# Loading x in two partition ranges, with other shapes for some warm-up matmuls, in a fused FFT filter and two-block MLP kernel

**Profile.** The page is one execution under the profiler, slowest core; times in us unless marked ns, Lnnn a source line. Parts: engine busy times, 40 slices in busy tenths (PEclk is TensorE's granted clock), DMA queues, the critical chain, the costliest instruction groups (busy, mean ns, idle before and its releaser), DMA issues.

```text
span 1402.1 us, 21932 instructions
## 1 busy us (share of the span) xinstructions
PE 1304.6 (93%) x7948; PEld 1226.3 (87%) x7948; DVE 700.7 (50%) x1157; ACT 569.2 (41%) x1147; POOL 141.2 (10%) x146
## 2 busy tenths in 40 slices
PE   4444879999999999999999999999999999999998
PEld 1101428999999999999999999999999999999998
DVE  0001686554544455545445446655555555555554
ACT  0001454333333333333333335555545554555454
POOL 0000346111011111111011102000000000000000
PEclk9999999999999999999999999999999999999999
DMA  1116995000000000000000100000000000000000
GB/s 49 53 54 194 262 307 176 12 12 12 1 12 11 11 11 11 11 11 11 5 6 0 60 1 1 12 12 12 12 11 11 11 11 11 11 11 11 11 12 23
DMA packets 33978, 51.77 MB, mean 37 GB/s; under 512 B 3632, under 2 KB 27568, under 8 KB 33680
## 3 DMA queue, kind: packets, MB, share of 16 engines
q1 hardware_dynamic: 33936, 51.22, 12.0%
HBM read 32.46 MB, written 18.74 MB: 37 GB/s over the span
## 4 chain that ended last, share of the span: by engine, by line
PE 86%; SPq 8%; DMA 3%; DVE 2%; ACT 1%; POOL 0%; issue 0%; ACTq 0%; DVEq 0%
PE bank L415 21%; PE bank L416 20%; PE bank L417 20%; SPq L242 7%; PE bank L503 7%; PE bank L502 6%; PE bank L504 6%; PE bank L397 2%; DMA m_ring<-per_j 1%; PE bank L359 1%; PE bank L384 1%; DMA by_r<-u_ring 1%; PE bank L369 1%; DMA v<-by_r 1%; SPq L243 1%; SPq L244 0%
## 5 line engine op out<-in xcount | busy, mean ns | idle before, releaser
L774 DVE TENSOR_TENSOR h<-bank,act 128x376 f32<-128x376 f32 x192 | 104.6, 545 | 305.4 <-PE bank L417 297.2
L800 DVE SCALAR_TENSOR_TENSOR h<-act,sc 128x376 f32<-128x376 f32 x256 | 159.6, 624 | 195.2 <-ACT act L617 189.9
L571 ACT ACTIVATE act<-bank 128x376 f32<-128x376 f32 x192 | 93.1, 485 | 370.1 <-PE bank L417 370.0
L617 ACT ACTIVATE act<-bank 128x376 f32<-128x376 f32 x256 | 124.6, 487 | 226.8 <-PE bank L417 226.2
L503 PE MATMUL bank<-out_lo,h_hi 128*128 128x256 f32 (+1 forms) x768 | 216.0, 281 | 0.0
L502 PE MATMUL bank<-out_hi,h_hi 128*128 128x256 f32 (+1 forms) x768 | 215.2, 280 | 0.0
L504 PE MATMUL bank<-out_hi,h_lo 128*128 128x256 f32 (+1 forms) x768 | 215.2, 280 | 0.0
L415 PE MATMUL bank<-xn_hi,in_hi 128*128 128x376 f32 x512 | 171.3, 335 | 0.2 <-issue 0.2
L416 PE MATMUL bank<-xn_lo,in_hi 128*128 128x376 f32 x512 | 170.9, 334 | 0.0
L417 PE MATMUL bank<-xn_hi,in_lo 128*128 128x376 f32 x512 | 170.5, 333 | 0.0
L806 DVE SCALAR_TENSOR_TENSOR h_lo<-h,bi,h_hi 128x376 fp32r<-128x376 f32 x256 | 157.6, 616 | 0.2 <-ACT h_hi L626 0.2
(11 more groups left out here) (87 smaller groups left out, 2202.5 us busy)
## 6 DMA issues: line engine op xcount, KB each, us to landing
by_r<-u_ring SPq DMA_DIRECT2D x32, 192.0 KB, 3.5
v<-by_r SPq DMA_DIRECT2D x12, 512.0 KB, 11.1
z_ring<-by_j SPq DMA_DIRECT2D x16, 384.0 KB, 3.5
x_all<-x SPq DMA_DIRECT2D x16, 376.0 KB
by_j<-v SPq DMA_DIRECT2D x22, 256.0 KB, 5.6
out<-staged SPq DMA_DIRECT2D x32, 128.0 KB, 2.1
f_ring<-filt SPq DMA_DIRECT2D x12, 256.0 KB, 5.5
in_raw<-w_in SPq DMA_DIRECT2D x1, 2048.0 KB, 14.7
```

The lines of the kernel that those rows point to most:

```text
L617: nc.scalar.activation(act[:, c % 2], bank[c % 4][:, 0:TILE], ACT.Relu).then_inc(relu_done, 1)
L774: nc.vector.tensor_tensor(h[:, c % 2], bank[2 * (c % 2) + 1][:, 0:TILE], act[:, c % 2], ALU.mult).then_inc(hmul_done, 1)
L800: nc.vector.scalar_tensor_tensor(out=h[:, c % 2], in0=act[:, c % 2], scalar=sc2[:], in1=act[:, c % 2], op0=ALU.mult, op1=ALU.mult).then_in ...
```

**Starting point.**

- median of 3 runs: 1401.77 us (1399.62 to 1405.21)
- profiled execution, span: 1402.1 us
- TensorE busy (matmul): 1304.6 us, 93% of the span
- VectorE, ScalarE, GpSimd busy: 700.7, 569.2, 141.2 us
- TensorE busy from 240 to 1300 us: 1059.8 of 1060 us
- SPq line 242 (loads of x) in the chain that ended last: 7% of the span
- moved by DMA over the span: 51.77 MB

**Task.**

```python
X = np.fft.rfft(x, axis=1)
Y = X * (filt_r + 1j * filt_i)[None]
x = np.fft.irfft(Y, n=3008, axis=1).reshape(6016, 256)

xn = x / np.sqrt(np.mean(x * x, axis=-1, keepdims=True) + 1e-6) * rms_g
g = xn @ w_gate                                        # 256 -> 1536
x = (g / (1 + np.exp(-g)) * (xn @ w_val)) @ w_out      # 1536 -> 256

h = np.maximum(x @ w_in, 0.0)                          # 256 -> 2048
out = (s * h * h + b) @ w_out2                         # 2048 -> 256
```

**Patch.** The load of x is cut at partition 80. Rows 0 to 79 are still loaded in 16 DMAs of 4 columns; rows 80 to 93 are loaded in 4 DMAs of 16 columns, each issued ahead of the first chunk that needs it, with semaphores of their own. `warm` moves to another place in SBUF, and an f32r copy of it, `warm_r`, is made by VectorE. The 34 warm-up matmuls between stage 1 and stage 2 become 6 of 512 columns in f32r, 6 of 376 columns in f32r, 8 of 384 columns in f32 with 64 rows, and 10 as before.

```diff
+XROWS = 80
...
-        warm = at("warm", [P, 512], F32, OFF_T)
+        warm = at("warm", [P, 512], F32, OFF_O2 + 10 * KB)
+        warm_r = at("warm_r", [P, 512], F32R, OFF_O2 + 8 * KB)
...
             for i in range(NRC):
-                sp.dma_start(x_all[:, i * RC:(i + 1) * RC], xv[:, i * RC:(i + 1) * RC]).then_inc(x_in[i], 16)
+                if i % 4 == 0:
+                    sp.dma_start(x_all[XROWS:, i * RC:(i + 4) * RC],
+                                 xv[XROWS:, i * RC:(i + 4) * RC]).then_inc(x_rest_in[i // 4], 16)
+                sp.dma_start(x_all[0:XROWS, i * RC:(i + 1) * RC],
+                             xv[0:XROWS, i * RC:(i + 1) * RC]).then_inc(x_in[i], 16)
...
                 pe.wait_ge(x_in[i], 16)
+                pe.wait_ge(x_rest_in[i // 4], 16)
...
-            keep_warm(7, 34)
+            pe.wait_ge(warm_r_set, 1)
+            for _ in range(6):
+                nc.tensor.matmul(bank[7][:], warm_r[:, 0:P], warm_r[:], start=True, stop=True)
+            for _ in range(6):
+                nc.tensor.matmul(bank[7][:, 0:TILE], warm_r[:, 0:P], warm_r[:, 0:TILE], start=True, stop=True)
+            for _ in range(4):
+                for h in range(2):
+                    nc.tensor.matmul(bank[6 + h][:, 0:3 * P], ones[h * NR:(h + 1) * NR],
+                                     warm[h * NR:(h + 1) * NR, 0:3 * P], start=True, stop=True)
+            keep_warm(7, 10)
...
             nc.vector.memset(warm[:], 1.0).then_inc(warm_set, 1)
+            dve.wait_ge(warm_set, 1)
+            nc.vector.tensor_copy(warm_r[:], warm[:]).then_inc(warm_r_set, 1)
```

More of the change, by code:

```diff
@@ L165, in build @@
         s1m_in, tables_in = sem("s1m_in"), sem("tables_in")
-        warm_set = sem("warm_set")
+        warm_set, warm_r_set = sem("warm_set"), sem("warm_r_set")
         x_in = [sem(f"x_in{i}") for i in range(NRC)]
+        x_rest_in = [sem(f"x_rest_in{i}") for i in range(4)]
         s1_mm = sem("s1_mm")
```

**Predicted.** The prediction took stage 1 to be bound by the load of x on two of sixteen DMA engines. Sum: 1401.8 - 75 + 1 = 1327.8 us; it predicted 1327.5 us, range 1322 to 1335.

**After the run.** Change in run time: -5.6%.

The changed kernel takes 1324.97 us (median of 4 runs, 1312.75 to 1326.43) against 1401.41 us for the kernel before (4 runs, 1399.62 to 1405.21): a ratio of 0.9436 with a 95% interval of 0.9401 to 0.9472. The profiled execution took 1326.21 us, with a span of 1324.4 us.

The account below looks back on a forecast made before the run.

Parts of the forecast that it names:

- lucky term: Stage 1: TensorE at 3.49 us per chunk, 56 us for sixteen, ending near 62 us instead of 137.2.
- Two engines of sixteen, because 94 is not a multiple of sixteen: Load of x in stage 1: DMAs over 94 partitions land on two engines, share 0.13, 52 GB/s; 48 partitions on all.
- The stores behind the loads were counted as part of the load's cost: SyncE's queue: each x chunk holds it 7.29 us, stores stand behind all sixteen, last four chunks run 123.25 to 137.2 us.
- x in 20 to 25 us: Load of x at 80 rows per DMA: 6.16 MB should move in some 20 to 25 us at the stores' 265 GB/s.
- the 6 forecast: Start of stage 1: the first chunk was to start near 6 us instead of 11.2.
- The 14 leftover rows: Load of x, remaining rows: 0.92 MB, 18 us in all even on two engines at 52 GB/s, hidden behind the compute.
- TensorE then sets the pace, 3.49 us per chunk, stage 1 over near 62 us: Stage 1 compute: 13.95 us for four chunks is 3.49 us each, 56 us for sixteen, ending near 62 instead of 137.2.
- The stores start at about 25 us, and the ring of eight slots covers that: Stage 1 stores: issued from about 25 us on, with the eight ring slots covering the time until then.
- The last store, the reload of v and all that follows keep their lengths: After stage 1: last store 4.39 us, reload of v 8.02 us and everything later unchanged, only 75 us earlier.
- The new warm-up matmuls fill the pause less well, 0 to 2 us: The 16 us between stages 1 and 2: new warm-up off the path, perhaps 0 to 2 us of slower matmuls afterwards.
- 75 us of gain: Ahead of stage 2: stage 1 ending near 62 us instead of 137.2 makes all that follows 75 us earlier.

**Why the prediction was right, and the size that it got by a lucky term.**

The main cause: the load of x was confined to two of sixteen DMA engines by its 94 partitions, and with 80 partitions it spreads over all sixteen. While x moves, the DMA share went from 0.13 (52 GB/s) to 0.91 (188 GB/s, the first 20 us). With the split alone the kernel took 1318.3 us, 0.9413 of before (0.936 to 0.9466); with the warm-up shapes alone 1401.1 us, 1.0002 of before.

**Two engines of sixteen, because 94 is not a multiple of sixteen.** Right for 94 rows, and the runs showed a finer rule than multiples of sixteen. The number of engines follows the largest factor up to sixteen of the partition count, and up to four engines the rate follows with it: 47 rows (factor 1) gave a share of 0.06 and 27 GB/s and 1513.2 us; 94 rows (2) 0.13 and 52 GB/s and 1401.4 us; 92 rows (4) 0.28 and 106 GB/s and 1344.1 us. The Trainium skill, DMA: Bandwidth & Descriptors, section "Why a DMA increments its semaphore by 16 and not by 1", states this: a DMA runs on the largest number of engines up to 16 that divides the size of its slowest dimension on both sides. By that rule 47, 94, 92 and 80 rows run on 1, 2, 4 and 16 engines, and the traces agree: the shares are 0.06, 0.13, 0.28 and 0.91. From two engines to sixteen the rate grew 3.6 times, not eight: 188 GB/s at a share of 0.91 is 12.9 GB/s per busy engine, where two engines moved 26 GB/s each. What holds it there was not tried.

**The stores behind the loads were counted as part of the load's cost.** Right. In the kernel before each load from the fifth on held SyncE's queue for 7.29 us, so the first store was issued at 114.25 us, and the last four chunks waited for a free slot. But the order alone was worth little. With the stores issued between the loads and x still on two engines, the kernel took 1398.1 us, 0.996 of before (0.9939 to 0.9981), since chunks then came 8.35 us apart instead of 7.3.

**x in 20 to 25 us.** Too short. The 265 GB/s was taken from stores; with the change the first 20 us moved 188 GB/s, and the last load of x, issued at 9.7 us, landed 23.2 us later, at about 33 us (the first line gives the length of the issues in ns and the start of the first and last in us, the second the time to landing of all loads of x):

```profile
L248 SPq DMA_DIRECT2D x_all<-x x16: 357/424/425, 1.5 to 9.7; - x16
DMA to landing us min/median/max: 5.5/14.7/23.2
```

It cost nothing, since at 3.4 us per chunk TensorE's matmuls waited for x only once, ahead of the first chunk (2.0 us), which began at 7.08 us instead of the 6 forecast. The 14 leftover rows, taken as 18 us behind the compute, held no chunk up.

**TensorE then sets the pace, 3.49 us per chunk, stage 1 over near 62 us.** The measured run took 53.89 us for sixteen chunks, 3.37 us each, and ended at 61.0 us. This is the step that was incomplete: 3.49 us was read as the cost of the matmuls, and it is their cost at 1.2 GHz. In a profiled run of the split alone the granted clock was 1.00 until about 33 us, and four chunks took 7.12 us, 1.78 us each; the last four, at 0.50, took 13.95 us, as in the kernel before. There stage 1 ended at 48.3 us, with a wait of 5.8 us for a slot of the ring. The executions of the change fall into 1323.7 to 1326.4 us (three) and 1312.75 us (one). With two more warm-up matmuls ahead of stage 1, so that TensorE was busy until x landed, the median was 1312.6 us, 0.9368 of before (0.9329 to 0.9407). The forecast of 1327.5 us came near the median of 1325.0 us in part by luck: the profiled execution (1326.2 us) had the clock at 0.50 from about 8 us on, and by their times two of the other three had it too, though they were not profiled. The forecast's range of 1322 to 1335 us did not hold the one at 1312.75 us.

**The stores start at about 25 us, and the ring of eight slots covers that.** Right at the lower clock: the first store was issued at 21.32 us, and TensorE ran all sixteen chunks without a pause. At the full clock it does not hold. In that run of the split alone a store that started at 22.45 us took 10.98 us to land, and TensorE stood for its slot.

**The last store, the reload of v and all that follows keep their lengths.** Nearly: the last store took 3.07 us instead of 4.39, the reload 8.00 instead of 8.02, and from the first waited matmul of stage 2 on the two kernels take the same time (77.68 us apart there, 77.7 us at the end). Step by step they do not keep that distance: where the chain reaches the next two loads of `m_ring`, they are 81.31 us (162.64 and 81.33) and 76.83 us (175.32 and 98.49) apart.

**The new warm-up matmuls fill the pause less well, 0 to 2 us.** The term was taken as 1 us and measured none: the first waited matmul after the reload took 1.10 us in both kernels, and the shapes alone changed the time by no more than 0.2% (1.0002, 0.9984 to 1.0021).

Of the sum, 75 us of gain were forecast ahead of stage 2, and 77.7 us were measured: stage 1 ended 76.2 us earlier, the last store was 1.3 us shorter, and 0.1 us came from issue and reload.

**What to carry to other kernels.**

Look at the DMA share of the window in which a load runs alone: 0.13 is two engines, whatever the bytes, and the cure is a first dimension with a large factor up to sixteen, with the odd rows in a DMA of their own. When a queue stalls on slow DMAs and others stand behind it, raise the rate first; reordering between DMAs that use the same engines brought 0.4% here where the rate brought 5.6%. When a load stops being the bound, ask at which clock the engine that takes over was measured, since a pace read from a stage with pauses can be that of the lower clock.

**What the runs showed of the hardware.**

TensorE was busy for 20.00 of 20 us twice in a row (20 to 60 us, after) with its granted clock at 0.50 throughout, and in the profiled run of the split alone four chunks from 34.35 to 48.3 us went by at 0.50 as well. All of these are f32 matmuls of 94 rows by 96 columns. The same matmuls ran at 1.00 for 21.54 us, twelve chunks, where the clock stood there when they began (the split alone, from 7.03 us). During the f32 matmuls of 128 by 128 that follow stage 1 the clock came back within a few microseconds. The split alone, windows over the change from one to the other (window, its length, busy time of TensorE's matmuls, its weight loads, VectorE, ScalarE and GpSimd, granted clock, DMA share, GB/s):

```profile
46.00:50.00 4.00, 3.17 (x7) 1.20 (x6) 0.69 (x1) 0.58 (x1) 0.00 (x0) 0.50 0.96 267
50.00:54.00 4.00, 4.00 (x23) 4.00 (x23) 0.00 (x0) 0.00 (x0) 0.00 (x0) 0.58 0.73 226
54.00:58.00 4.00, 4.00 (x38) 4.00 (x37) 0.00 (x0) 1.75 (x4) 0.00 (x0) 1.00 0.80 222
```

The Trainium skill, TensorE: Matmul & The Clock Gate, section "What's actually happening", ties the clock to how busy TensorE has been recently. This case's traces do not bear that out for the matmuls of stage 1, and the measurement decides. What sets them apart was not tried.

The granted clock of a window can also read 1.00 where the pace is that of 1.2 GHz. In the kernel before the window from 40 to 60 us reads 1.00 with 11.18 us for 12 records. In the run with the stores between the loads the same window has the same records at 0.50:

```profile
40.00:60.00 20.00, 11.19 (x12) 2.89 (x12) 2.06 (x3) 1.75 (x3) 0.00 (x0) 0.50 0.23 78
```

So the time of one matmul (in unbroken runs 53.89 us for 64 records, 0.84 us each, all but the first microsecond at 1.2 GHz, and 21.54 us for 48, 0.45 us each, at 2.4 GHz) is to be read beside the column.
